# Local attention in front of two MoE layers: windows of 32 tokens by 64 keys in place of 64 tokens by 96 keys

## What was changed

The unit becomes one chunk of 32 tokens with its own 64 keys (16 to the left, its own 32, 8 to the right and 8 memory keys). A row of the scores holds 8 heads of 64 keys in place of 8 of 96. Scores go to pieces of 64 rows by 32 columns, values to pieces of 64 rows by 64 columns. Transposed probabilities hold two heads on 128 rows, so value products of even and odd heads read different row halves, and each row half writes a bank of its own. The key and value windows are laid out anew on the host and grow to 4096 bytes on each of 128 partitions.

```diff
-UNIT = 2 * CHUNK
-WIN = LEFT + UNIT + RIGHT
+CHUNKS = 4
+WIN = LEFT + CHUNK + RIGHT
 KEYS = WIN + NMEM
-STRIPES = KEYS // 32
+STRIPES = 2 * KEYS // 32
...
-        k_sb = [ra.take(f"k_sb{n}", [P, PAIRS, 2, KEYS], F32) for n in range(2)]
-        v_sb = [ra.take(f"v_sb{n}", [P, 2, DM], F32) for n in range(2)]
+        k_sb = [ra.take(f"k_sb{n}", [P, PAIRS, CHUNKS, KEYS], F32) for n in range(2)]
+        v_sb = [ra.take(f"v_sb{n}", [P, CHUNKS, DM // 2], F32) for n in range(2)]
...
-        probT = ra.take("probT", [P, NU * P], F32)
+        probT = ra.take("probT", [P, PAIRS * P], F32)
...
-        attn_ps = bank(2)
+        attn_ps = bank(2, 2).rearrange("p (r n) -> p r n", r=2)[:, :, 0:2 * P].rearrange("p r (m t) -> p r m t", m=2)
...
             def scores(b):
...
                 for a in range(PAIRS):
-                    for half, c in ((0, 0), (1, 1), (0, 1), (1, 0)):
-                        rows, u = slice(half * D, (half + 1) * D), half * PAIRS + a
-                        last = mm(ps[c * UNIT:(c + 1) * UNIT, u * P:u * P + KEYS],
-                                  q_sb[b.par][rows, a, c * UNIT:(c + 1) * UNIT],
-                                  k_sb[b.par][rows, a, c, :], start=True, stop=True)
+                    for c in range(CHUNKS):
+                        for half in range(2):
+                            rows, toks = slice(half * D, (half + 1) * D), slice(c * CHUNK, (c + 1) * CHUNK)
+                            last = mm(score_ps(b)[toks, half, a, :], q_sb[b.par][rows, a, toks],
+                                      k_sb[b.par][rows, a, c, :], start=True, stop=True)
...
             def probs_turn(b, pr=prob):
...
-                for u in range(NU):
-                    last = nc.tensor.transpose(score_ps[0:KEYS, u * P:(u + 1) * P], pr[:, u, :], ident)
+                for m in range(PAIRS):
+                    last = turn_heads(pr, m)
...
             def attention(b):
...
-                for a in range(PAIRS):
-                    for half, c in ((0, 0), (1, 0), (0, 1), (1, 1)):
-                        at = (half * PAIRS + a) * P + c * UNIT
-                        last = mm(attn_ps[half * D:(half + 1) * D, a * P + c * UNIT:a * P + (c + 1) * UNIT],
-                                  v_sb[b.par][0:KEYS, c, a * P + half * D:a * P + (half + 1) * D],
-                                  probT[0:KEYS, at:at + UNIT], start=True, stop=True)
+                pe.sem_inc(attn_go_s, 1)
+                for c in range(CHUNKS):
+                    for both in range(2):
+                        for r, half in ((0, 0), (1, 1), (0, 1), (1, 0)):
+                            m, rows, toks = 2 * half + both, slice(r * KEYS, (r + 1) * KEYS), slice(c * CHUNK, (c + 1) * CHUNK)
+                            last = mm(attn_ps[half * D:(half + 1) * D, r, both, toks],
+                                      v_sb[b.par][rows, c, m * D:(m + 1) * D],
+                                      probT[rows, m * P + c * CHUNK:m * P + (c + 1) * CHUNK], start=True, stop=True)
```

More of the change, by code:

```diff
@@ L33 @@
 CHUNK, LEFT, RIGHT, NMEM = 32, 16, 8, 8
-UNIT = 2 * CHUNK
-WIN = LEFT + UNIT + RIGHT
+CHUNKS = 4
+WIN = LEFT + CHUNK + RIGHT
 KEYS = WIN + NMEM
 PAIRS = H // 2
-NU = PAIRS * (P // UNIT)
+NU = H
 DM = H * D
@@ L189, in build @@
         e_sb = ra.take("e_sb", [P, DF], F32)
-        prob_quads = ra.take("prob_quads", [P, QUADS * NU * 32], F32)
+        prob_quads = ra.take("prob_quads", [P, QUADS * PAIRS * 32], F32)
+        ra.at += QUADS * PAIRS * 32 * 4
         u_at = ra.at
@@ L200, in build @@
         stage_at = ra.at
-        by_stripe = prob[:, :, :].rearrange("p u n -> p (u n)").rearrange("p (b u j) -> p b u j", b=STRIPES, u=NU)
-        by_quad = prob_quads[0:KEYS, :].rearrange("p (m u i) -> p m u i", m=QUADS, u=NU)
+        by_stripe = prob[:, :, :].rearrange("p u n -> p (u n)").rearrange("p (b u j) -> p b u j", b=STRIPES, u=PAIRS)
+        by_quad = prob_quads[:, :].rearrange("p (m u i) -> p m u i", m=QUADS, u=PAIRS)
         stage = ra.take("stage", [P, 2 * YW], F32)[:, 0:CH]
@@ L266, in build, with score_ps, by_half @@
         fold_ps = bank(4)[:, 0:KF * 2 * E]
-        score_ps = bank(6, 2)
-        early_ps = bank(4, 2)
+        probT_ps = bank(6, 2).rearrange("p (h n) -> p h n", h=2)[:, :, 0:2 * P]
+        def score_ps(b):
+            first = 4 if isinstance(b.i, int) and 0 < b.i < BY_DMA else 6
+            halves = bank(first, 2).rearrange("p (h n) -> p h n", h=2)[:, :, 0:PAIRS * KEYS]
+            return halves.rearrange("p h (a n) -> p h a n", a=PAIRS)
+        def by_half(ap):
+            return ap.rearrange("p (h a) -> p h a", h=2)
         tot_late_ps = bank(6)[:, NBLK * E:NBLK * E + E]
@@ L307, in build @@
         attn_s = sem("attention_done")
+        attn_go_s = sem("attention_begun")
         xhi_s = sem("xT_high_ready")
@@ L462, in load_v @@
                 at_least(sp, attn_s, b.i - 1)
-                sp.dma_start(v_sb[b.par][0:KEYS, :, :].rearrange("p c n -> p (c n)"),
+                sp.dma_start(v_sb[b.par][:, :, :].rearrange("p c n -> p (c n)"),
                              v_in[bass.ds(b.i, 1), :, :].rearrange("o p n -> p (o n)")).then_inc(v_s[b.par], 16)
@@ L721, in high_weights, with exp_start @@
                     last.then_inc(split_hi, 1)
-            def exp_start(b, units=range(NU), pr=prob, ps=score_ps):
+            def exp_start(b, units=range(NU), pr=prob):
                 if 0 in units:
@@ L728, in exp_start @@
                 for u in units:
-                    last = nc.scalar.activation(pr[:, u, :], ps[:, u * P:u * P + KEYS], ACT.Exp, scale=D ** -0.5,
+                    last = nc.scalar.activation(pr[:, u, :], score_ps(b)[:, u // PAIRS, u % PAIRS, :], ACT.Exp, scale=D ** -0.5,
                                                 bias=smax[:, 1, u:u + 1], accum_out=ssum[:, 0, u:u + 1])
@@ L741, in exp_units @@
                 for u in units:
-                    last = nc.scalar.activation(by_stripe[:, :, u, :],
-                                                score_ps[:, u * P:u * P + KEYS].rearrange("p (b j) -> p b j", b=STRIPES),
+                    r, m = u % 2, u // 2
+                    last = nc.scalar.activation(by_stripe[:, 2 * r:2 * r + 2, m, :],
+                                                score_ps(b)[:, u // PAIRS, u % PAIRS, :].rearrange("p (b j) -> p b j", b=2),
                                                 ACT.Exp, scale=D ** -0.5, bias=smax[:, 1, u:u + 1],
@@ L750, in copy_half_probsT @@
                 act.wait_ge(half_pT_ps_s, 1)
-                nc.scalar.activation(probT[0:KEYS, 0:BANK], score_ps[0:KEYS, 0:BANK], ACT.Copy)
+                nc.scalar.activation(probT[:, 0:2 * P], probT_ps[:, 0, :], ACT.Copy)
                 act.wait_ge(pT_ps_s, 1)
-                nc.scalar.activation(probT[0:KEYS, BANK:], score_ps[0:KEYS, BANK:], ACT.Copy).then_inc(pT_s, 1)
+                nc.scalar.activation(probT[:, 2 * P:], probT_ps[:, 1, :], ACT.Copy).then_inc(pT_s, 1)
             def copy_probsT(b):
@@ L757, in copy_probsT @@
                 at_least(act, attn_s, b.i)
-                nc.scalar.activation(probT[0:KEYS, :], score_ps[0:KEYS, :], ACT.Copy).then_inc(pT_s, 1)
+                nc.scalar.activation(probT[:, :].rearrange("p (h n) -> p h n", h=2), probT_ps, ACT.Copy).then_inc(pT_s, 1)
             def high_x(b):
@@ L763, in high_x @@
                 at_least(act, h_s, b.i)
-                nc.scalar.activation(xT_hi[:, :, :].rearrange("p a t -> p (a t)"), attn_ps, ACT.Copy).then_inc(xhi_s, 1)
+                nc.scalar.activation(xT_hi[:, :, :].rearrange("p (m r) t -> p r m t", r=2), attn_ps, ACT.Copy).then_inc(xhi_s, 1)
             def exp_h(b):
@@ L885, in _ @@
             high_weights(range(2, 4))
-            exp_start(At(0, 1), range(NU), prob_start, early_ps)
+            exp_start(At(0, 1), range(NU), prob_start)
             act.wait_ge(late_in_s, 32)
@@ L891, in _ @@
             high_x(At(0, 1))
-            exp_start(At(0, 2), range(NU), prob, early_ps)
+            exp_start(At(0, 2), range(NU), prob)
             square_u(At(0, 0))
@@ L1006, in _, with mask_scores, top_scores @@
             masks = consts_bf[:, C_MASK:C_IOTA_BF].rearrange("p (a n) -> p a n", a=POS)
-            def mask_scores(b, ps=score_ps):
+            def mask_scores(b):
                 dve.wait_ge(score_s, b.i + 1)
-                units = ps.rearrange("p (u n) -> p u n", u=NU)[:, :, 0:KEYS]
-                nc.vector.tensor_tensor(units, units, masks[:, bass.ds(b.i % POS, 1), :].to_broadcast([P, NU, KEYS]),
+                units = score_ps(b)
+                nc.vector.tensor_tensor(units, units, masks[:, bass.ds(b.i % POS, 1), :].unsqueeze(1).to_broadcast([P, 2, PAIRS, KEYS]),
                                         ALU.add).then_inc(masked_s, 1)
-            def top_scores(b, ps=score_ps):
+            def top_scores(b):
                 dve.wait_ge(masked_s, b.i + 1)
-                units = ps.rearrange("p (u n) -> p u n", u=NU)[:, :, 0:KEYS]
```

(68 more changed lines are left out.)

## The program it belongs to

```python
B, H, S, D = 4, 8, 768, 64
chunk, left_ctx, right_ctx, n_mem = 32, 16, 8, 8
for c in range(S // chunk):
    l_start, r_end = max(0, c * chunk - left_ctx), min(S, (c + 1) * chunk + right_ctx)
    q_c = q[:, :, c * chunk:(c + 1) * chunk]
    k_full = concatenate([mem_k, k[:, :, l_start:r_end]], axis=2)
    v_full = concatenate([mem_v, v[:, :, l_start:r_end]], axis=2)
    scores = (1 / sqrt(D)) * matmul(q_c, k_full.transpose(0, 1, 3, 2))
    scores = scores - max(scores)
    a = exp(scores)
    a = a / (sum(a) + 1e-09)
    out[:, :, c * chunk:(c + 1) * chunk] = matmul(a, v_full)
# then, on x = out as 3072 rows of 512:
#   h = x @ w_in (512 -> 1024); solu = h * softmax(h); layer norm * g; @ w_out (1024 -> 512)
#   top-1 gate over 8 experts, relu(x @ w1[e]) @ w2[e], scaled by the two gates
```

## Baseline

| what | value |
| --- | --- |
| median of 3 runs (lowest, highest) | 695.13 us (695.03, 697.92) |
| the profiled execution: its own time, span | 696.95 us, 695.2 us |
| TensorE matmul busy, share of span | 672.1 us, 97% |
| VectorE, ScalarE, GpSimd busy | 71%, 51%, 33% |
| chain that ended last, TensorE's share | 81% |
| of it value products (L1503), scores (L1478) | 4%, 2% |
| key window and value window, each transfer | 384 KB, 384 KB |
| probabilities into stripes, each of three transfers a block | 128 KB |
| read from and written to HBM | 73.78 MB, 14.09 MB |

### One profiled run, no edit

The page is one execution under the profiler, slowest core; times in us unless marked ns, Lnnn a source line. Parts: engine busy times, 40 slices in busy tenths (PEclk is TensorE's granted clock), DMA queues, the critical chain, the costliest instruction groups (busy, mean ns, idle before and its releaser), DMA issues.

```text
span 695.2 us, 16569 instructions
## 1 busy us (share of the span) xinstructions
PE 672.1 (97%) x5100; PEld 578.2 (83%) x5101; DVE 490.6 (71%) x803; ACT 354.8 (51%) x825; POOL 232.3 (33%) x480
## 2 busy tenths in 40 slices
PE   8897999999999999999999979999999999999996
PEld 7776989899899989989988758888888888788885
DVE  5777888888888888887726638545868676777542
ACT  5764666566656656664425526224554445454220
POOL 0223145645411211111211434444453444445341
PEclk9999999999999999999999999999999999999999
DMA  9916786787676676652145597954979797964432
GB/s 309 351 39 184 222 212 197 216 206 202 171 194 149 158 192 151 159 130 69 62 146 177 183 242 219 233 139 96 275 205 267 212 272 218 253 163 107 103 97 57
DMA packets 77514, 125.76 MB, mean 181 GB/s; under 512 B 11614, under 2 KB 44638, under 8 KB 77344
## 3 DMA queue, kind: packets, MB, share of 16 engines
q1 hardware_dynamic: 52224, 84.62, 44.3%
q0 software_dynamic: 9408, 24.07, 11.6%
q10 hardware_dynamic: 15840, 16.52, 10.8%
HBM read 73.78 MB, written 14.09 MB: 126 GB/s over the span
## 4 chain that ended last, share of the span: by engine, by line
PE 81%; DMA 7%; issue 3%; DVE 3%; ACT 3%; POOL 1%; ACTq 1%; DVEq 0%; POOLq 0%
PE banks L1460 73%; PE banks L1503 4%; PE banks L1478 2%; DMA x_quads<-xs 2%; DMA weights<-w_both 2%; DMA xs<-x_rows,rows_now 1%; DMA r_quads<-r_sb 1%; POOL x_quads L656 1%; ACT prob L742 1%; ACTq L859 1%; DVE e_sb L1080 0%; PE banks L1619 0%; POOL out L666 0%; DVE slots_hi_lo L1400 0%; ACT prob_start L729 0%
## 5 line engine op out<-in xcount | busy, mean ns | idle before, releaser
L1460 PE MATMUL banks<-slots_hi_lo,rT_hi 128*128 128x512 f32 x464 | 143.4, 390 | 0.4 <-issue 0.4
L1460 PE MATMUL banks<-slots_hi_lo,xsT_hi 128*128 128x512 f32 x464 | 125.9, 394 | 6.3 <-DVE xsT_lo L1250 3.8
L1460 PEld LDWEIGHTS banks<-slots_hi_lo,xsT_hi 128*128 128x128 f32 x464 | 87.4, 190 | 26.2 <-issue 8.2
L1460 PEld LDWEIGHTS banks<-slots_hi_lo,rT_hi 128*128 128x128 f32 x464 | 86.8, 188 | 18.9 <-issue 1.1
L1460 PE MATMUL banks<-slots_hi_lo,rT_lo 128*128 128x512 f32 x232 | 90.3, 389 | 0.0
L1460 PE MATMUL banks<-wout_hi,uT_hi 128*128 128x264 f32 x384 | 81.0, 292 | 2.3 <-ACT x L805 2.1
L1460 PE MATMUL banks<-wout_hi,uT_lo 128*128 128x264 f32 x384 | 77.9, 284 | 0.0
L1460 PE MATMUL banks<-wout_lo,uT_hi 128*128 128x264 f32 x384 | 77.9, 284 | 0.0
L656 POOL DMA_DIRECT2D x_quads<-xs x108 | 61.1, 571 | 41.0 <-DMA xs<-x_rows,rows_now 33.8
L1260 DVE TENSOR_TENSOR rT_lo<-banks,rT_hi 128x1024 fp32r<-128x1024 f32 x29 | 35.5, 1225 | 52.4 <-ACT rT_hi L870 50.2
L1460 PE MATMUL banks<-slots_hi_lo,xsT_lo 128*128 128x512 f32 x232 | 72.0, 392 | 0.0
(11 more groups left out here) (182 smaller groups left out, 1236.3 us busy)
## 6 DMA issues: line engine op xcount, KB each, us to landing
raw_w<-experts SPq DMA_DIRECT2D x112, 256.0 KB, 4.3
r_quads<-r_sb ACTq DMA_DIRECT2D x104, 128.0 KB
u_quads<-u_sb SPq DMA_DIRECT2D x88, 128.0 KB, 3.3
v_sb<-v_win SPq DMA_DIRECT2D x24, 384.0 KB, 5.2
k_sb<-k_win SPq DMA_DIRECT2D x22, 384.0 KB, 3.8
prob_quads<-prob SPq DMA_DIRECT2D x63, 128.0 KB, 3.8
x_quads<-xs POOLq DMA_DIRECT2D x108, 64.0 KB
x_rows<-x SPq DMA_DIRECT2D x24, 264.0 KB, 2.1
```

What stands on the lines that cost most here:

```text
L1460: ins = mm(o, lhs, rhs(part, k, n), start=(k == first and lhs is not None and part == 0 and parts == (0, 1)), stop=(k == final and parts = ...
```

## Measured

Change in run time: -0.45%.

| | before | after |
| --- | --- | --- |
| median of 16 runs each (lowest, highest) | 696.23 us (694.15, 698.80) | 693.10 us (691.67, 696.97) |
| ratio, 95% interval | | 0.9955 (0.9941 to 0.9970) |
| the profiled execution: its own time, span | 696.95 us, 695.2 us | 694.70 us, 692.9 us |
| matmul records on TensorE | 5100 | 6624 |
| VectorE busy | 71% | 66% |

What follows compares the result with a forecast made beforehand. The prediction took TensorE to bound the first 400 us, with small products limited by issue at 26 ns; 695.1 - 6.2 (values) - 0.5 (left over after opening gains and bytes cancel) = 688.4 us, range 683.5 to 692.0.

Steps and rivals of the forecast that it cites:

- the case to which it gave 0.15: Whole kernel: time within 0.5% of the kernel before; chance 0.15, beside 0.80 for faster and 0.05 for slower.
- The bound: Attention and scores, first 400 us: TensorE is the limit, so only shortening the value and score bursts counts, 24 times each.
- Both bursts keep 32 products.: Value and score bursts of the loop: each still has 32 products after the change, values on four pieces instead of two.
- 26 ns is the pace at which small products can be issued.: Small-product bursts: scores at 26 ns each already run at the issue pace; values at 34 ns would fall to it.
- the values' term: Value bursts in the loop: each falls from 1.08 to 0.82 us, 24 x 0.26 = 6.2 us saved.
- The forecast's faster case, near 669 us: Both bursts: if pieces, not issue, bind the scores' 26 ns, each goes to 0.41 us, saving 26 us; no separate chance.
- nothing from eight pieces: Score bursts: already at the 26 ns issue pace, so going to eight pieces saves no time.
- 2 us of shorter vector work: Opening 60 us: VectorE's shorter score passes and halved 2.0 us transpose, partly on the path, save about 2 us.
- 2 us of more bytes: Opening: five key and value windows grow from 384 to 512 KB each; 640 KB more at 321 GB/s costs 2.0 us.

## Afterwards

### Why the prediction was wrong: twice the products, and turns that don't shrink

The cause of the outcome: in the loop of attention and products, where TensorE is never idle, the change gained almost nothing, because the time of a burst of small products is the number of turns on its busiest piece of the array times the time of one turn, and neither fell for the values. A turn is one weight load and one matmul on each piece. Before, a burst of values was 16 turns on two pieces; after, 16 turns on four; a turn took 58 ns in both. The burst went from 1.08 to 1.06 us and the step of the loop from 13.39 to 13.37 us, 0.5 us over the whole loop. The other 2.6 us of the measured 3.1 us fit what the opening gained where nothing disturbed it (2.5 us), but no single run shows this split. The forecast had given a gain of over 0.5% a chance of 0.80; the 0.45% measured lies in the case to which it gave 0.15.

- *The bound.* That TensorE limits the loop, and that only the two bursts count there, held: with VectorE's maximum taken twice (16.6 us more work for it) the step stayed within 0.01 us, and where the two bursts got 0.73 us shorter, with half as many products, the step got 0.76 us shorter.
- *"Both bursts keep 32 products."* The forecast kept the count of products and so let the bursts shrink on twice the pieces. This is the step that failed first. The 32 on the chain of waits were matmul records, two for each product in the source, and the description of the kernel before took them for products as well; the source made 16 products a burst (4 pairs by 4) and now makes 32 (4 by 4 by 2). The records say 64. On twice the pieces that gives each piece of the values as many turns as before.
- *"26 ns is the pace at which small products can be issued."* The forecast took the scores' mean as a bound by issue, to which the values would fall from 34 ns. Wrong too. On different pieces matmuls start 6 to 7 ns apart, in both kernels. The mean of 34 ns for the values before was 58 ns a turn over 2 pieces, that of 26 ns for the scores 82 ns a turn over 4, plus the entry into the burst; after, 58 over 4. So the values' term, 24 x 0.26 = 6.2 us, measured 24 x 0.02 = 0.5 us. The forecast's faster case, near 669 us, did name the pieces as the bound, which they are; it halved both bursts only because it kept the count of products.
- *Columns.* With half as many products, each twice as wide, the values fell from 1.06 to 0.62 us and the step to 12.61 us, at the same total of columns. 32 moving columns take the turn of 64. With more it grows: the scores' turn on four pieces was 59 ns with 64 keys in that run, 82 ns with 96 before. The Trainium skill, "TensorEngine Tiling (Array Packing)", section Instruction Overhead, puts an overhead of about 60 cycles on each matmul, so that up to about 60 columns it takes as long as with one, and warns against taking a tiling factor from a dimension that is already small. The trace agrees in kind: 58 ns, weight load included, for 32 and for 64 columns.
- *The scores.* The forecast gave them nothing from eight pieces. They did gain a shorter turn, 56 ns for 8 matmuls in place of 82 for 4, but only for the first 32 of the 64 (0.24 us); the other 32 took 0.40 us and ate the gain (0.79 us for 0.82, and the products between the bursts took 11.51 us for 11.48). It is a matter of how many have gone before: with the head pairs in another order the break stayed at the 32nd, and with six long matmuls in the middle it was gone. That fits a stock of instructions that runs out when pairs are used up faster than they come; no run shows where the stock sits. The Trainium skill, "TensorE: Matmul & The Clock Gate", section Back-to-back issue gap, speaks of a reorder window 64 deep through which pairs of weight load and matmul pass; the break after 32 pairs, 64 instructions, is at that number, but no run shows that it is the cause. That the scores gain nothing came out nearly right (0.03 us) by luck, for a wrong reason.
- *The opening.* The forecast let 2 us of shorter vector work and 2 us of more bytes cancel, in an opening of 60 us; it lasts to 89 us. Measured, the loop's first values began 2.5 us sooner than before in a run of the changed kernel, with only its head pairs in another order, whose opening was undisturbed (86.72 against 89.22 us). The cost of the bytes is the part that was missized: about nothing for 2.0 us. Seven windows, not five, were issued in the first 20 us, and still the weights were there 0.2 to 0.4 us sooner than before (in that run the last scaling of them began at 16.43 against 16.81 us), as 7.09 MB arrived in place of 6.42, at 355 GB/s in place of 321. With extra transfers of 128 KB beside the old windows, the old kernel took 700.3 us, 0.6% or 4.2 us more, and its loop began 5.1 us later (94.34 us), so bytes can bind there; why the new layout is faster to load wasn't isolated, only that it is. The rest of the gain was in small pieces on the chain of waits: one transpose burst of 0.87 us became 0.44, mask and maximum of one block 1.95 us became 1.41, the exponentials 2.6 us became 2.4 three times.
- *What varies.* In the profiled run of the change a part of this was lost again: the transfers that lay out the probabilities of block 5 in stripes took 5.3 us to land, TensorE idled 2.4 us up to 88.4 us, and the clock fell to the lower of its two levels (1.2 of 2.4 GHz) for some 3.4 us, which made one step 1.3 us longer. In the four runs of kernels made from it whose idle stretch there was 0.6 to 1.1 us long, the clock stayed at its upper level. Putting those stripes ahead in the queue made the kernel slower (697.3 us), as the wait went over to the next transfer and the idle stretch grew to 3.6 us. How often the idle stretch comes in the change's other runs isn't known.

The sum that the traces bear: 0.5 us in the loop and 2.5 us in an undisturbed opening, 3.0 us at the last value burst (326.65 us with the head pairs in another order, 329.64 before). That this is near the measured 3.1 us doesn't prove it, as each kernel was profiled once and the time behind that burst varies by more, with the same code there:

| profiled run | loop's first values, us | last values | span | last values to the end |
| --- | --- | --- | --- | --- |
| before | 89.22 | 329.64 | 695.2 | 365.6 |
| before, with more bytes | 94.34 | 334.55 | 697.1 | 362.6 |
| changed | 88.39 | 329.70 | 692.9 | 363.2 |
| changed, head pairs in another order | 86.72 | 326.65 | 688.7 | 362.1 |
| changed, score burst cut in two | 86.74 | 329.22 | 694.5 | 365.3 |
| changed, stripes ahead of the windows | 89.78 | 331.66 | 694.1 | 362.4 |
| changed, maximum taken twice | 87.44 | 327.40 | 689.9 | 362.5 |

The last column moves by 3.5 us and doesn't follow the change. In the profiled run of the changed kernel the whole gain lies there. What sets it wasn't tested. The step of the loop, in contrast, repeats: nearly every one is 13.38 or 13.39 us before and 13.37 us after, in every run that leaves it alone.

### What to carry to other kernels

Count turns on the busiest piece, not instructions and not columns: smaller pieces help only if each one gets fewer load-and-matmul turns, or turns that are still long enough to shrink. Before an xN of the profile is used, tie it to the loops of the source, as one product can be two records. Bytes cost by the rate at which they arrive, and that rate isn't fixed: here a larger load came in the same time, and smaller extra ones cost 4 us. And where identical code varies by 3.5 us between two profiles, a gain of 3 us is read from a stretch that repeats, not from the difference of two spans.

### What the runs showed of the hardware that was not expected

- Matmuls on different pieces of the array start 6 to 7 ns apart; the next one on the same piece, with its weight load, comes 56 to 59 ns later with 32 or 64 moving columns of float32, and 82 ns later with 96. One product of float32 operands is two such pairs in the trace, one of float32r operands a single matmul.
- Eight pieces used 32 pairs of load and matmul in 0.24 us, and the next 32 took 0.40 us; after six long matmuls the fast pace was back. The values' 64 pairs, at 14.5 ns each, had no such break.
- Cutting a burst of 64x32 products in two, with whole-array products between, cost 0.31 us for the second change of division, and brought 0.16 us. The Trainium skill, "TensorEngine Tiling (Array Packing)", section Key Properties, says that changing the tiling mode drains the engine; the measured cost agrees in kind.
- More bytes in the first 20 us went with a higher rate, 355 for 321 GB/s, when the value windows went from 96 partitions to 128 and the key windows, on 128 already, from 3072 to 4096 bytes on each. The same growth as separate transfers to 32 partitions went with 276 GB/s. The cause wasn't isolated.
